# MLP 1's second-layer groups one group further ahead in TensorE's order, in a kernel of tap mixing and two MLPs

**Profiler page.** One profiled execution on the slowest core, in us unless ns is written; L12 is line 12 of the kernel. 1 busy time (PEld: TensorE's weight loads), 2 busy tenths in 40 slices (PEclk: granted clock), 3 DMA queues, 4 the chain that ended last, 5 costly groups with the idle time before them and its releaser, 6 DMA issues.

```text
span 1454.7 us, 20302 instructions
## 1 busy us (share of the span) xinstructions
PE 1295.5 (89%) x6016; PEld 1065.2 (73%) x6016; DVE 1163.6 (80%) x1752; ACT 1256.0 (86%) x1974; POOL 982.7 (68%) x716
## 2 busy tenths in 40 slices
PE   1789999999999999999999999999999999999876
PEld 1568777777877777777777877777787777777754
DVE  7757888778888777888777788777788877788877
ACT  3568999989899898989989899998989989898877
POOL 5487686767768676676867768776776867654422
PEclk9899999999999999999999999999999999999999
DMA  7300010000000000000000001000000000000000
GB/s 190 103 1 31 1 34 9 11 30 11 30 0 11 30 11 30 11 30 0 11 30 11 30 0 41 0 11 30 11 30 0 11 30 11 1 12 1 1 11 12
DMA packets 12256, 31.57 MB, mean 22 GB/s; under 512 B 1220, under 2 KB 7490, under 8 KB 11712
## 3 DMA queue, kind: packets, MB, share of 16 engines
q1 hardware_dynamic: 11936, 31.19, 6.9%
q10 hardware_dynamic: 288, 0.00, 0.0%
HBM read 24.89 MB, written 6.29 MB: 21 GB/s over the span
## 4 chain that ended last, share of the span: by engine, by line
DVE 45%; PE 23%; issue 16%; ACT 11%; POOL 2%; DMA 1%; DVEq 0%; ACTq 0%; SPq 0%; POOLq 0%
DVE work L579 10%; DVE work L581 9%; DVE hid L530 9%; DVE work L527 8%; PE acc L407 7%; PE hid L387 3%; DVE work L534 3%; PE hid L388 3%; PE hid L391 3%; PE hid L389 3%; PE hid L390 3%; DVE in_tail L559 2%; DVE g L547 2%; ACT L353 2%; POOL g_lo L258 2%
## 5 line engine op out<-in xcount | busy, mean ns | idle before, releaser
L265 POOL TENSOR_TENSOR work<-work 128x512 f32<-128x512 f32 x256 | 331.3, 1294 | 232.3 <-ACT work L348 228.3
L258 POOL TENSOR_TENSOR g_lo<-g,g_hi 128x512 fp32r<-128x512 f32 x256 | 335.5, 1322 | 217.7 <-ACT g_hi L315 217.2
L407 PE MATMUL acc<-down,work 128*128 128x192 f32 x2048 | 380.6, 329 | 40.9 <-DVE work L534 40.9
L407 PEld LDWEIGHTS acc<-down,work 128*128 128x128 f32 x2048 | 343.9, 190 | 78.3 <-DVE work L534 43.4
L387 PE MATMUL hid<-in_hi,up_hi 128*128 128x512 f32 x512 | 247.8, 484 | 90.0 <-DVE work L581 54.4
L547 DVE TENSOR_TENSOR g<-hid,g 128x512 f32<-128x512 f32 x256 | 170.5, 685 | 108.1 <-ACT g L309 107.7
L579 DVE TENSOR_TENSOR work<-work,hid 128x512 f32<-128x512 f32 x256 | 174.5, 682 | 100.5 <-ACT work L348 100.1
L309 ACT ACTIVATE g<-hid 128x512 f32<-128x512 f32 x256 | 150.1, 598 | 84.8 <-PE hid L391 53.1
L344 ACT ACTIVATE work<-hid,neg 128x512 f32<-128x512 f32 x256 | 196.6, 768 | 13.9 <-PE hid L391 12.0
L389 PE MATMUL hid<-in_hi,up_lo 128*128 128x512 f32 x512 | 204.7, 400 | 0.0
L388 PE MATMUL hid<-in_lo,up_hi 128*128 128x512 f32 x512 | 204.5, 399 | 0.0
(11 more groups left out here) (76 smaller groups left out, 1990.5 us busy)
## 6 DMA issues: line engine op xcount, KB each, us to landing
x_rows<-in_x SPq DMA_DIRECT2D x14, 960.0 KB
out<-res SPq DMA_DIRECT2D x16, 384.0 KB, 2.3
work<-in_moe_w_in SPq DMA_DIRECT2D x2, 1024.0 KB, 11.9
work<-in_moe_w_in SPq DMA_DIRECT2D x4, 512.0 KB, 13.0
taps<-in_weight_gen SPq DMA_DIRECT2D x16, 112.0 KB, 2.0
work<-in_moe_w_out SPq DMA_DIRECT2D x1, 1536.0 KB, 19.6
down<-in_moe_w_out SPq DMA_DIRECT2D x1, 1536.0 KB, 9.4
x_rows<-in_x SPq DMA_DIRECT2D x1, 768.0 KB
```

What stands on the lines that cost most here:

```text
L258: nc.gpsimd.tensor_tensor(g1_lo[:, cc, :], g1[:, cc % G_SLOTS, :], g1_hi[:, cc, :].bitcast(F32), ALU.subtract).then_inc(lo1_ready, 1)
L265: nc.gpsimd.tensor_tensor(quad[:, jj % W_SLOTS, :], quad[:, jj % W_SLOTS, :], lin[:, jj % A_SLOTS, :], ALU.add).then_inc(q_ready, 1)
L407: mm = nc.tensor.matmul(acc2[:, t // 2, t % 2 * D:(t % 2 + 1) * D], acts[:, t * P:(t + 1) * P], down2[:, c, :], start=(c == 0 and t % 2 == ...
```

**Timings so far.**

- time, median of 3 runs: 1456.74 us (1456.34 to 1456.78)
- profiled execution, its own time: 1456.5 us
- its span: 1454.7 us
- PE busy: 1295.5 us, 89%
- ACT busy: 1256.0 us, 86%
- DVE busy: 1163.6 us, 80%
- POOL busy: 982.7 us, 68%
- mean granted TensorE clock: 0.992
- chain that ended last: DVE 45%, PE 23%, issue 16%, ACT 11%

**Computes.**

```python
w = exp(weight_gen - max);  w = w / (sum(w) + 1e-9)            # 8 heads, 7 taps
x = einsum('bshk,bskhg->bshg', w, rows s-6 .. s of x)          # -> (8192, 192)

h = x @ moe_w_in;   g = h - tanh(h);   x = g @ moe_w_out       # MLP 1

h = x @ moe2_w_in                                              # MLP 2
P = a0 + a1*h + a2*h**2 + a3*h**3
Q = 1 + |b0|*|h| + |b1|*h**2
out = (P / (Q + 1e-6)) @ moe2_w_out
```

**Patch.** In a second loop in which MLP 1's second layer has groups, PE's order was one group `down1` in each slot `cc`, for chunk `cc`. After the change, slot 0 has group 0, slot 1 has groups 1 and 2, slots 2 to 6 have the group of the next chunk (3 to 7), and slot 7 has none. The waits of a group are the same. No other engine's program is touched, and the matmuls are the same in number and operands.

```diff
+            def mlp1_down(n, half, cc):
+                c = half * HALF + cc
+                if c == 0:
+                    wait(pe, in2_ready, n)
+                pe.wait_ge(lo1_ready, n * NC + c + 1)
+                down1_chunk(c, g1_hi[:, cc, :], g1_lo[:, cc, :])
+
@@ second loop of a half, after up(1, c, ...) @@
                         if has1(n):
-                            if c == 0:
-                                wait(pe, in2_ready, n)
-                            pe.wait_ge(lo1_ready, n * NC + c + 1)
-                            down1_chunk(c, g1_hi[:, cc, :], g1_lo[:, cc, :])
+                            if cc < 2:
+                                mlp1_down(n, half, cc)
+                            if 1 <= cc < HALF - 1:
+                                mlp1_down(n, half, cc + 1)
```

**Outcome.** Run time went up by 2.7%.

The kernel takes 1496.23 us (median; 1494.6 to 1498.02), before 1456.57 us in the runs beside it: a ratio of 1.0273 (95% interval 1.0255 to 1.029), 39.7 us slower. The profiled execution took 1496.9 us. PE has the same 6016 matmuls, yet it is 37 us longer busy; DVE, ACT and POOL have their times of before to within 4 us.

A forecast was written before the change was run, and what follows sets the result against it. The prediction took DVE's chain of waits to bound the second loop, with PE following; 0 us removed and 0 us added summed to 0, so it forecast 1456.7 us, range 1454.2 to 1459.2 us.

The forecast's parts named there:

- the moved group fills PE's waits in the early slots: Second loop, slots 1 to 3: the moved 1.2 us group fits PE's waits of 1.03 us (first half) or 1.28 us (second).
- DVE's chain keeps its time: Second loop: the chain of waits lies on DVE, 3.44 us per slot, running without a break from the third slot.
- the 0.17 us of lateness: First halves: MLP 2's second layer starts 0.17 us later; without DVE slack, 2.6 us over 15 blocks, giving 1459.3 us.
- PE end up to 1.2 us earlier: Slot 7 of the second loop: without its group, PE ends up to 1.2 us earlier.
- the wait of 1.23 us: Next first loop: PE stands 1.23 us until DVE's last read of the bank ends; forecast only to grow.
- removed 0, added 0: Whole path: 0 us removed, as PE's second chunk still waits for the same DVE operation; 0 us added by delayed chunks.
- the two groups in slot 1: Rival in the experiments: the doubled slot 1 delays the second loop; no chance given.
- a denser PE: Rival in the experiments: PE became too dense in the second loop and is throttled for that; no chance given.

**Why the prediction was wrong.**

The change made the kernel 39.7 us slower (1496.23 against 1456.57 us, ratio 1.0273, 1.0255 to 1.029), where no change was forecast. The main cause is TensorE's clock. With no group left in the last slot of a second loop (MLP 2's first layer, with the second-layer groups between its chunks), PE stands 2.0 us, not 1.2 us, before the second chunk of the next first loop (MLP 1's first layer); behind 24 of 29 such waits its granted clock falls from 1.00 to 0.50 for 3 to 4 us; and there PE sets the pace, so that each fall costs about 1.6 us.

- **The order's effect on the second loop was right.** The forecast said that the moved group fills PE's waits in the early slots and that DVE's chain keeps its time. The first group of MLP 2's second layer starts 10.91 us after the first chunk in a first half, before it was 10.92 us; the 0.17 us of lateness that the forecast feared did not show. DVE's operations on two neighbouring chunks still start 3.44 us apart (733.47 and 736.91 us).
- **The longer wait was forecast, and as a wait it is free.** The forecast had PE end up to 1.2 us earlier and the wait of 1.23 us grow, and it became 2.01 us. In the five cases without a fall of the clock, the way to the next such wait takes 43.02 us in one kind of half and 43.17 us in the other, before 43.02 and 43.18 us.
- **The step that failed is "removed 0, added 0".** It took it that an idle stretch of PE that ends on the same DVE operation leaves the work behind it as it was. The runs showed otherwise: the same thirteen matmuls took 4.33 us with the clock at 0.50 and 2.73 us at 1.00. From the first to the last of the 29 waits are 1242.89 us, before 1205.94 us: 36.95 us for the 23 falls in between, 1.61 us each, and the 24th falls behind the last wait. The profiled execution is 40.4 us longer in all; the other 1.85 us lie ahead of the first of these waits (129.68 us, before 127.83 us), and are not the new order's, for with that order and the repeated matmuls told of below the same place came at 125.85 us. The profile before gave a warning that was not used: its mean granted clock of 0.992 is below 1, and its chain of waits lies on PE alone from 731.18 to 741.20 us, right behind the wait. It even held two waits as long as the forecast allowed this one to become (1.23 + 1.2 us), in the last blocks, where MLP 1 is done. Behind both the granted clock falls to 0.50 (the windows from 1388 and 1422 us have a mean of 0.59 and 0.66, the next ones 0.50):

```profile
1387.34 0.50 PE L387 MATMUL hid<-in_hi,up_hi 128*128 128x512 f32 x1 [2.36 <-DVE work L581]
...
1421.58 0.50 PE L387 MATMUL hid<-in_hi,up_hi 128*128 128x512 f32 x1 [2.37 <-DVE work L581]
```

- **More work made it as fast again, less work made it as slow.** With the changed order kept and the first chunk of the next loop made twice, 145 matmuls more, the wait was 0.84 us, the clock did not fall there and the time was 1456.04 us (ratio to before 1.0002, 0.9992 to 1.0011). With the order of before kept and the last slot's group left out, 150 matmuls fewer, the wait was 2.0 us, the clock fell behind 23 of 29 waits and the time was 1496.04 us (1.0271, 1.0251 to 1.0291). Neither the two groups in slot 1 nor a denser PE can explain these two together. With the two groups in slot 1 and the empty slot moved from the last to the fourth, 7.4 us were lost (1.0053, 1.0036 to 1.007), with five falls of the clock, behind waits of 1.97 us in the new hole.

On the two levels of the clock, the Trainium skill ("TensorE: Matmul & The Clock Gate", section "What's actually happening") says that a monitor of how busy PE has been lately sets TensorE's clock to 1.2 or 2.4 GHz. The trace agrees as far as it goes: the granted clock is 1.00 or 0.50 in whole windows, and it falls behind waits of 2.0 us and not behind those of 0.84 and 1.21 to 1.23 us between the loops.

What stays open is what decides in the single case: between the loops the wait was 2.0 us each time, and the clock fell behind 24 of 29 in the changed kernel, but behind 5 of 13 waits of 1.97 us where the fourth slot of the second loop was left empty.

**What to carry to other kernels.**

TensorE's idle time was off the critical path here and still not free, because the work behind it was on the path: before work is moved out of PE's last busy slot, look at how long PE will stand there in one piece and at the granted clock behind the longest waits that the trace already has. Where PE waits anyway, waiting in several short pieces (0.29, 0.74 and 1.2 us in the kernel before) was better here than in one of 2.0 us, and work that nobody needs, put into the wait, won back the whole loss. When PE's busy time rises with the number of matmuls unchanged, read the granted clock in narrow windows first.

**What the runs showed of the hardware that had not been expected.**

A single wait of PE of 2.0 us, with PE at work on both sides of it, was enough to lower the granted clock to 0.50 for 3 to 4 us, most times but not every time; waits of 1.21 to 1.23 us in the same place lowered it in none of their cases. The fall mostly comes with PE already back at work: in the kernel with the last slot's group left out PE resumed at 747.59 us, and the window from 748 to 749 us still has a mean clock of 0.89, so that the fall lies near 748.8 us. In some cases it comes at the end of the wait: in the changed kernel PE resumed at 530.43 us, and the mean of 0.63 from 530 to 531 us puts the fall near 530.3 us.
